# Two-block expert steps and a values product in two passes, in an attention and expert kernel

## What was changed

The values product of all heads after the first batch uses a stationary tile that holds the high values in one half of its columns and the low values in the other; it makes two passes (with the high and the low probabilities), and VectorE adds the two halves of the result. In these heads ScalarE normalises unit 2 and VectorE the others, the last unit among them. The lists of items are changed in two places. An expert step makes first all seven products and then all six out tiles; the router rounds go to one a step; the scaling of expert 0's sum and the joining of expert 1's are spread out; GpSimd's and ScalarE's work in a step is put in another order.

```diff
-ON_SCALAR = (0, 3)
+ON_SCALAR, ON_SCALAR_LATER = (0, 3), (2,)
-ORDERS = ["g g g S0 S1 P0p g S2 P1p T0 g g g T1 S3 g g T2 g g T3",
-          "g g S0 g P0p S1 g S2 g g g T0 P1p g S3 g T1 g g T2 T3"]
+ORDERS = ["g g g S0 S1 P0p g S2 P1p T0 g g T1 S3 g g T2 g g T3",
+          "g g S0 g P0p S1 g S2 g g g T0 P1p g S3 g T1 g T2 g T3"]
-COLUMNS = [(1, 6), (2, 6), (2, 12), (3, 6), (4, 6), (4, 12), (5, 6), (6, 6)]
+COLUMNS = [(1, 3)] + [(r + 1, 0) for r in range(1, SINKHORN)]
...
+        def x_under(i, j, k):
+            (q0, q1), r0 = HALVES[k], HD * (1 - j % 2)
+            return PS[r0:r0 + HD, out_at(i, k):out_at(i, k) + q1 - q0]
+        def v_split(i, j):
+            if first_batch(i):
+                return VH[:, :, HD:2 * HD], VL[:, :, HD:2 * HD]
+            c = 0 if j % 2 else 2 * HD
+            return VL[:, :, HD:2 * HD], VL[:, :, c:c + HD]
...
 # VectorE, the remainder of the values
-                dve.tensor_tensor(lo, src, hi.bitcast(F32), ALU.subtract).then_inc(s_xl, 1)
+                if first_batch(i):
+                    dve.tensor_tensor(lo, src, hi.bitcast(F32), ALU.subtract).then_inc(s_xl, 1)
+                else:
+                    dve.tensor_tensor(lo, src, hi.bitcast(F32), ALU.subtract).then_inc(s_xr, 1)
+                    dve.wait_ge(s_xr, joined(i, j, k))
+                    dve.tensor_tensor(lo, x_under(i, j, k), lo.bitcast(F32), ALU.add).then_inc(s_xl, 1)
...
 # TensorE, values
-                        passes += [(q, vh, ph), (q, vh, pl), (q, vl, ph)]
+                        if first_batch(i):
+                            passes += [(q, vh, ph), (q, vh, pl), (q, vl, ph)]
+                        else:
+                            passes += [(q, vl, ph), (q, vl, pl)]
...
 # TensorE, one expert step
                 for m in range(NP):
                     if n < STEPS:
                         product(n, n // NUNIT, m)
-                    routing(k, max(2 * m - 1, 0))
-                    if m > 0:
-                        out_tile(k, m - 1)
-                        routing(k, 2 * m)
+                    routing(k, m)
+                for t in range(TPS):
+                    out_tile(k, t)
+                    routing(k, NP + t)
...
 # VectorE, one expert step: u2, u3, the four low parts, z12, z21, and then
+                for t in range(TPS):
+                    add_out(k, s, e, q, t)
+                    routing(k, NP + t)
+                if MERGE < k <= MERGE + TPS:
+                    join(k - MERGE - 1)
```

More of the change, by code:

```diff
@@ L17 @@
+import itertools
 from contextlib import ExitStack
@@ L93 @@
 LO_11, LO_22, LO_12, LO_21 = range(1, 5)
-TILES = [3, 4, 5, 0, 1, 2]
 EARLY_LOGITS = 4
@@ L100 @@
 SPOTS = NP + TPS
-COLUMNS = [(1, 6), (2, 6), (2, 12), (3, 6), (4, 6), (4, 12), (5, 6), (6, 6)]
[L102 to L105, removed]
+COLUMNS = [(1, 3)] + [(r + 1, 0) for r in range(1, SINKHORN)]
+COLUMNS_READ = [(1, 3)] + [(r + 1, 1) for r in range(1, SINKHORN)]
+MAX_TURN, MAX_ROW, MAX_SPREAD, MAX_READ, FIRST_ROWS = (0, 6), (0, 7), (0, 9), (0, 10), (1, 0)
+ROWS_DONE = [FIRST_ROWS] + [(r, 10) for r in range(1, SINKHORN)]
 UNSCALED = 2
@@ L137 @@
 ALONE_ORDER = "S0 T2p T3p S1 S2 P0p S3 T0 P1p T1"
-ON_SCALAR = (0, 3)
+ON_SCALAR, ON_SCALAR_LATER = (0, 3), (2,)
 FIRST_ORDER = "g T0 g g S3 T1 g g g T2 g g T3 g"
-ORDERS = ["g g g S0 S1 P0p g S2 P1p T0 g g g T1 S3 g g T2 g g T3",
-          "g g S0 g P0p S1 g S2 g g g T0 P1p g S3 g T1 g g T2 T3"]
+ORDERS = ["g g g S0 S1 P0p g S2 P1p g T0 g g T1 S3 g g T2 g g T3",
+          "g g S0 g P0p S1 g S2 g g g T0 P1p g S3 g T1 g T2 g T3"]
 NEXT_ORDER = "g g S0 g g S1 P0p g P1p g g S2"
@@ L191 @@
        "turned_lo": (0, 1), "x_lo": (0, 1), "add": (0, 1), "norm": (2, 2), "k_lo": (0, 3),
-       "silu": (1, 1), "value": (1, 1), "gated_lo": (2, 3), "decay": (3, 1),
+       "silu": (1, 1), "value": (1, 1), "gated_lo": (2, 3), "norm_scalar": (3, 3), "decay": (3, 1),
        "q_lo": (0, 1), "v_lo": (2, 2), "g_lo": (1, 1)}
@@ L342, in build @@
         s_score = sem("scores_done"); s_bias = sem("scores_biased"); s_exp = sem("exp_done")
-        s_den = sem("den_done"); s_rec = sem("rec_done"); s_norm = sem("probs_normed"); s_norma = sem("probs_normed_alone")
+        s_den = sem("den_done"); s_rec = sem("rec_done"); s_norm = sem("probs_normed"); s_norma = sem("probs_normed_scalar")
         s_pt = sem("probs_turned"); s_pth = sem("probs_t_hi_done"); s_ptl = sem("probs_t_lo_done")
-        s_pv = sem("values_summed"); s_xh = sem("x_hi_done"); s_xl = sem("x_lo_done")
+        s_pv = sem("values_summed"); s_xh = sem("x_hi_done"); s_xl = sem("x_lo_done"); s_xr = sem("x_rest_done")
         s_rh = sem("route_hi_done"); s_rl = sem("route_lo_done")
@@ L444, in alone_scores, with scalar_units @@
             return first_batch(i) and j < NH
+        def scalar_units(i, j):
+            return ON_SCALAR if alone_scores(i, j) else ON_SCALAR_LATER
         def on_scalar(i, j, u):
-            return alone_scores(i, j) and u in ON_SCALAR
+            return u in scalar_units(i, j)
         def normed(i, j, u):
-            mine = NU - len(ON_SCALAR)
+            mine = [x for x in range(NU) if on_scalar(i, j, x) == on_scalar(i, j, u)]
+            first = len(ON_SCALAR) if on_scalar(i, j, u) else NU - len(ON_SCALAR)
             if alone_scores(i, j):
-                return mine * j + len([x for x in range(u + 1) if x not in ON_SCALAR])
-            return heads(i, j, NU, u + 1) - len(ON_SCALAR) * NH
+                return first * j + mine.index(u) + 1
+            return first * NH + len(mine) * (heads(i, j, 1, 0) - NH) + mine.index(u) + 1
         def k_lo(eng, i, j):
@@ L492, in x_place, with joined @@
                     PS[r0:r0 + HD, out_at(i, k):out_at(i, k) + q1 - q0])
+        def x_under(i, j, k):
[6 more added lines that the diff above has]
+            return VL[:, :, HD:2 * HD], VL[:, :, c:c + HD]
+        def joined(i, j, k):
+            return heads(i, j, 2, k + 1) - 2 * NH
         def x_place_kt(i, c, dst, k):
@@ L658, in step @@
                         sp.wait_ge(s_ea, TPS * k + t + 1)
-                        row = SCT * s + PARTS * TILES[t]
-                        sp.dma_start(out[row:row + PARTS, :], ACC[:, TILES[t], :]).then_inc(s_out, 16)
+                        row = SCT * s + PARTS * t
+                        sp.dma_start(out[row:row + PARTS, :], ACC[:, t, :]).then_inc(s_out, 16)
                 if k + 2 < STEPS:
@@ L722, in g_lo, with w_lo @@
                                    ALU.subtract).then_inc(s_glo, 1)
-            def w_lo(n):
+            def w_lo(n, part):
+                a, b = ((A22, S1), (S1, S4 + 1))[part]
                 pool.wait_ge(s_ws, 4 * n + 4)
[L727 to L730, removed]
+                pool.wait_ge(s_wh, 2 * n + part + 1)
+                pool.tensor_tensor(WL[n % 2][:, a:b, :], WR[n % 2][:, a:b, :],
+                                   WH[n % 2][:, a - A22:b - A22, :].bitcast(F32), ALU.subtract).then_inc(s_wl, 1)
             def u_lo(n):
@@ L767, in work @@
                     pool.wait_ge(s_vhi, heads(i, a, 1, 1))
-                    pool.tensor_tensor(VL[:, :, HD:2 * HD], VRAW[:], VH[:, :, HD:2 * HD].bitcast(F32),
-                                       ALU.subtract).then_inc(s_vlo, 1)
+                    hi, lo = v_split(i, a)
+                    pool.tensor_tensor(lo, VRAW[:], hi.bitcast(F32), ALU.subtract).then_inc(s_vlo, 1)
                 piece = weight_piece(i, kind, a, b)
@@ L773, in work @@
                 if lag == 0 and kind == "W" and b == 2:
-                    w_lo(a)
+                    w_lo(a, 0)
+                    w_lo(a, 1)
                 if lag == 1 and kind == "W" and b == 3:
@@ L791, in step @@
                 if k + 2 < STEPS:
-                    w_lo(k + 2)
+                    w_lo(k + 2, 0)
+                if k + 1 < STEPS:
+                    z22(k + 1)
+                if k + 2 < STEPS:
+                    w_lo(k + 2, 1)
                 if k + 1 < STEPS:
                     u_lo(k + 1)
-                    z22(k + 1)
                 if x_stage(k):
@@ L845, in v_hi @@
                 need(act, s_pv, heads(i, j, 2, 0))
-                act.activation(VH[:, :, HD:2 * HD], VRAW[:], ACT.Copy).then_inc(s_vhi, 1)
+                act.activation(v_split(i, j)[0], VRAW[:], ACT.Copy).then_inc(s_vhi, 1)
             def x_hi(i, j, k):
@@ L909, in work @@
                     exps(i, a, b)
-                if kind == "S" and on_scalar(i, a, b) and lag == 3:
+                if kind == "S" and on_scalar(i, a, b) and behind(i, lag, "norm_scalar"):
                     norm_alone(i, a, b)
@@ L963, in hidden_hi, with scale @@
             def hidden_hi(n):
+                scaled = iter(range(TPS if n == MERGE + 1 else 0))
+                def scale():
+                    for t in itertools.islice(scaled, 1):
+                        acc_scaled(t)
+                scale()
                 hi(n, 0, 0, bank(0, TH), s_m, NP * n + P2)
+                scale()
```

(64 more changed lines are left out.)

## The computation

```python
# attention with decay: 4 batches, 8 heads, 576 positions, head size 64
cum = np.cumsum(np.log(np.clip(f, 1e-4, 1.0)), axis=-1)
scores = q @ k.T / 8 + cum[:, None] - cum[None, :]         # causal mask, then softmax
attn = exp(scores - max) / (sum + 1e-9)
x = attn @ v                                               # 2304 tokens x 512
# gated layer, 512 -> 1536 -> 512
x = (silu(x @ w_gate) * (x @ w_val)) @ w_out
# 8 experts, 512 -> 1024 -> 512, every token through all of them
P = np.exp(x @ moe2_w_gate - max)
for _ in range(8):                                         # router rounds
    P /= P.sum(1, keepdims=True) + 1e-9
    P /= P.sum(0, keepdims=True) + 1e-9
    P *= N / E
out = sum(P[:, e:e + 1] * (np.maximum(x @ w1[e], 0.0) @ w2[e]) for e in range(8))
```

## Where the time went without the edit

| | before |
|---|---|
| median of 3 runs | 2243.33 us (2243.18 to 2244.76) |
| the profiled execution | 2242.89 us, span 2241.1 us |
| TensorE busy | 2198.1 us (98%), 12570 matmuls |
| VectorE busy | 1546.1 us (69%) |
| ScalarE busy | 972.3 us (43%) |
| GpSimd busy | 1211.9 us (54%) |
| chain that ended last | PE 94%, POOL 3%, DVE 1% |

### Its profile

One profiled execution on the slowest core, in us unless ns is written; L12 is line 12 of the kernel. 1 busy time (PEld: TensorE's weight loads), 2 busy tenths in 40 slices (PEclk: granted clock), 3 DMA queues, 4 the chain that ended last, 5 costly groups with the idle time before them and its releaser, 6 DMA issues.

```text
span 2241.1 us, 34710 instructions
## 1 busy us (share of the span) xinstructions
PE 2198.1 (98%) x12570; PEld 2018.5 (90%) x12570; DVE 1546.1 (69%) x3317; ACT 972.3 (43%) x1908; POOL 1211.9 (54%) x985
## 2 busy tenths in 40 slices
PE   6799999999999999999999999999999999999999
PEld 5699999999999888888889898988888888888998
DVE  6678788788766777666667666666667666666665
ACT  7756565556543334333343333333343333333332
POOL 7766666666456445454455544445466454545443
PEclk9799999999999999999999999999999999999999
DMA  5333333333321121212222221222212222121221
GB/s 152 87 110 103 107 113 113 106 110 107 98 76 39 48 73 60 76 57 76 65 68 75 86 76 57 76 70 62 76 57 76 91 70 75 57 76 57 76 71 62
DMA packets 142010, 178.57 MB, mean 80 GB/s; under 512 B 10448, under 2 KB 112848, under 8 KB 138768
## 3 DMA queue, kind: packets, MB, share of 16 engines
q1 hardware_dynamic: 141840, 176.36, 25.9%
HBM read 171.53 MB, written 4.79 MB: 79 GB/s over the span
## 4 chain that ended last, share of the span: by engine, by line
PE 94%; POOL 3%; DVE 1%; issue 1%; ACT 1%; DMA 0%; POOLq 0%; SPq 0%; DVEq 0%; ACTq 0%
PE psum L1347 58%; PE psum L1490 31%; PE psum L1418 3%; PE psum L1396 2%; POOL decay L700 1%; POOL qk_split L461 0%; POOL qk_split L714 0%; POOL decay L708 0%; POOL v_lo L768 0%; POOL g_lo L721 0%; DMA neg_cum_rows<-neg_cum 0%; DMA w_pieces<-w_expert 0%; PE psum L1539 0%; ACT probs L817 0%; ACT qk_split L841 0%
## 5 line engine op out<-in xcount | busy, mean ns | idle before, releaser
L729 POOL TENSOR_TENSOR w_pieces_lo<-w_pieces,w_pieces_hi 128x768 fp32r<-128x768 f32 x192 | 406.8, 2141 | 730.8 <-DVE w_pieces L1159 730.8
L1280 DVE SCALAR_TENSOR_TENSOR acc<-psum,route_p,acc 128x512 f32<-128x512 f32 x516 | 385.9, 749 | 241.5 <-PE psum L1347 240.6
L1347 PE MATMUL psum<-u_hi,hidden_lo 128*128 128x512 f32 x1152 | 457.4, 397 | 0.0
L1347 PE MATMUL psum<-u_lo,hidden_hi 128*128 128x512 f32 x1152 | 454.9, 395 | 0.0
L1490 PE MATMUL psum<-x_pieces_hi,w_pieces_hi 128*128 128x384 f32 x1344 | 449.5, 334 | 0.0
L1490 PE MATMUL psum<-x_pieces_hi,w_pieces_lo 128*128 128x384 f32 x1344 | 449.1, 334 | 0.0
L1347 PE MATMUL psum<-u_hi,hidden_hi 128*128 128x512 f32 x1152 | 448.0, 389 | 0.0
L951 ACT ACTIVATE hidden_hi<-z 128x384 fp32r<-128x384 f32 x288 | 149.0, 524 | 415.7 <-DVE z L1249 207.1
L871 ACT ACTIVATE w_pieces_hi<-w_pieces 128x768 fp32r<-128x768 f32 x192 | 183.4, 955 | 245.8 <-DMA w_pieces<-w_expert 204.2
L1490 PEld LDWEIGHTS psum<-x_pieces_hi,w_pieces_hi 128*128 128x128 f32 x1344 | 252.5, 188 | 23.9
L1490 PE MATMUL psum<-x_sums_lo,w_pieces_hi 128*128 128x384 f32 x768 | 258.2, 336 | 0.0
(11 more groups left out here) (134 smaller groups left out, 4109.2 us busy)
## 6 DMA issues: line engine op xcount, KB each, us to landing
w_pieces<-w_expert SPq DMA_DIRECT2D x192, 256.0 KB, 3.1
u_raw<-w_expert SPq DMA_DIRECT2D x96, 512.0 KB, 4.7
g_raw<-w_gated SPq DMA_DIRECT2D x24, 1024.0 KB, 5.0
qk_raw<-qk SPq DMA_DIRECT2D x64, 288.0 KB, 4.3
g_raw<-w_gated SPq DMA_DIRECT2D x24, 512.0 KB, 3.5
neg_cum_rows<-neg_cum SPq DMA_DIRECT2D x32, 288.0 KB, 4.4
out<-acc SPq DMA_DIRECT2D x18, 256.0 KB, 3.4
v_raw<-v_main SPq DMA_DIRECT2D x32, 128.0 KB, 3.0
```

Of the source, the lines that this page charges most:

```text
L729: pool.tensor_tensor(WL[n % 2][:, a:b, :], WR[n % 2][:, a:b, :], WH[n % 2][:, a - A22:b - A22, :].bitcast(F32), ALU.subtract).then_inc(s_w ...
L1280: dve.scalar_tensor_tensor(out=acc, in0=y, scalar=p, in1=acc, op0=ALU.mult, op1=ALU.add)\
L1347: last = pe.matmul(out_ap, a, b, start=start and i == 0, stop=stop and i == len(passes) - 1)
```

## Expected

The prediction took TensorE to bound the kernel in both changed places. 2243.3 - 19.7 + 3 = 2226.6 us, moved to 2225 by a small gain at fewer switches of width; range 2215 to 2234.

## On the chip

Run time went down by 1.1%.

The changed kernel takes 2219.24 us (median of 4 runs, 2219.21 to 2219.36), the kernel before 2243.55 us beside it: a ratio of 0.9887, 95% interval 0.9875 to 0.9899. That is 24.3 us less. The prediction said 2225 us, 18 us less.

What follows compares the result with a forecast made beforehand.

Steps and rivals of the forecast that it cites:

- In the expert stage there is nothing to win: Expert stage: same 78 matmuls a step, 0.2 us each, 15.6 us a step without a gap; no change expected.
- unless alternating widths costs something: Expert stage: exception to no gain; a small gain at fewer switches of width would move 2226.6 to 2225 us.
- Seven matmuls a head fewer, 19.7 us, all on the path: Values product, 24 heads after the first batch: two passes for three, 168 matmuls of 0.117 us out, about 19.7 us less.
- 3 us come back as waits: Attention stage: the longer value chain and one item order with less between values and next turn give back 3 us.
- One list has one gated product less: Attention item lists: one order has one gated product less between the values and the next turn; part of the 3 us.
- VectorE's chain of hidden parts ends in time: Expert stage: VectorE's hidden parts must end inside the block of out tiles; its 65% share leaves room; no change expected.
- The feared 0.4 us of waiting a step, 38 us in all: Expert stage: late hidden parts, three banks too few, 95 steps wait; about 2262 us; slower was given 0.07.

## Looking back

### Why the prediction was right in its range and wrong in two of its terms

**The main cause.** The gain of 24.3 us has two halves. With the new order of the expert steps alone, and the values product in three passes, the kernel takes 2231.95 us, 12.1 us less than before. It comes from fewer changes of matmul width. A run is a stretch of matmuls of one width, and a distance is the time from one start to the next: a run of 512-column matmuls (out tiles) begins with distances of 224 to 236 ns, 231.5 ns on average, and settles at 226.7 ns only at the tenth. Before, products of 384 columns cut the runs off after six, so no out tile reached the settled distance. With one run of each width in a step, the extra over the settled distances (226.7 ns, and 173.3 ns for products) falls from about 200 ns a step (6 x 29 for out tiles, 6 x 4.5 for products) to about 80 (40 and 28 for the two beginnings, 12 scattered later in the run); 120 ns in 94 steps are 11.3 us, and the stretch from first product to last out tile became 11.1 us shorter. With the out tiles of the old alternating order cut to the products' 384 columns, the median distance at every place of a run was 173 to 174 ns. The rest, 12.3 us in the traces, comes from the attention stage with its values product.

**"In the expert stage there is nothing to win": wrong.** The prediction read 200 busy of 200 us as a queue without slack and divided it by the count, 0.2 us a matmul. Both are true, and hide that the matmuls of 512 columns stood 231.5 ns apart on average, where 226.7 was to be had. It named the way ("unless alternating widths costs something") and gave it 1.6 us; it measured 11 to 12. So the step that failed is the term for the expert stage, put at 1.6 us without a row to size it. The trace before had six out matmuls in 1.39 us, 232 ns each. What was lacking is a steady distance to hold them against, and no run of out tiles before was long enough to show one; the uneven distances inside the runs could have raised the question.

**"Seven matmuls a head fewer, 19.7 us, all on the path": right.** Measured by the distances of starts in the stage, all values matmuls of the 24 heads took 62.0 us before and 40.5 us after: 21.5 us. The prediction had taken the cost of the passes over 256 columns for all of them.

**"3 us come back as waits": a third of what came back.** The stage became 12.3 us shorter, not 21.5, so 9.2 us came back. TensorE's busy time between 109 and 604 us fell from 493.1 to 486.6 of 495 us. With the additions of the second half left out (488 and 422 ns a head, 22 us of VectorE's time in all), the kernel took 2215.18 us, 4.1 us less; its stage was 6.1 us shorter in the trace, and TensorE's turns (its matmuls that transpose the probabilities) waited neither for the low parts of the probabilities turned before nor for the remainder of the values. So about half to two thirds of what came back belongs to these additions. Their duration was costed right, 0.91 us a head; their place was not. In the changed kernel's trace VectorE is nowhere idle for more than 0.2 us from one such addition, at 298.66 us, to a low part of the turned probabilities, done at 303.11 us, and TensorE's next turn waits 1.01 us for that. Whether the load or the longer chain weighs more was not tried apart.

The other 3 us are, by the waits, three of 1.05 us for the addition of gated pieces, and they have a cause of their own: ahead of that addition VectorE's low part of a gated value took 3.65 us, where it took 0.44 us undisturbed, and it ended only behind the last of three GpSimd instructions. One of the three (start, duration; "x2" is two instructions in a row):

```profile
397.60 3.65 DVE L1153 TENSOR_TENSOR gated_lo<-gated_raw,gated_hi 128x288 fp32r<-128x288 f32 x1
401.17 0.81 DVE L1132 TENSOR_TENSOR x<-psum,x 128x288 f32<-128x288 f32 x2
...
397.03 1.42 POOL L736 TENSOR_TENSOR qk_split<-qk_raw,qk_split 128x576 fp32r<-128x576 f32 x1
398.42 2.51 POOL L743 TENSOR_TENSOR g_lo<-g_raw,g_hi 128x512 fp32r<-128x512 f32 x2
...
401.67 0.40 PE L1379 MATMUL psum<-xh,g_hi 128*128 128x288 f32 x1 [1.05 <-DVE x L1132]
```

With the old lists of items no such low part takes over 1.22 us there and these waits are gone, but ten waits for the remainder come instead, and the time is the same, 2219.36 us.

**"One list has one gated product less": a misreading.** The product is moved from behind the turn to ahead of it. The 3 us that the prediction drew from it were a guess of the right sign for another reason.

**"VectorE's chain of hidden parts ends in time": right.** Hidden parts are what VectorE makes of the products for the next step's out tiles. The feared 0.4 us of waiting a step, 38 us in all, did not come: TensorE shows 200.00 of 200 us, though 93 of VectorE's hidden parts did take longer than before (below). The prediction's terms missed in opposite directions, about 10 us more from the expert stage and 4 us less from attention (12.3 us instead of 16.7). That the time still lay in its range is in part luck.

### What to carry to other kernels

A stretch that shows TensorE 100% busy can still be slower than it need be, here by 231.5 against 228.1 ns for a matmul of 512 columns, on average over all places of a run before and after: hold the distance of starts against the distance late in a long run of the same shape, place by place. Where matmuls of two widths share an engine, long runs of each are worth trying, and a copy with both widths made equal tells whether the width or the alternation costs. When passes are bought with work on an engine that is 80% busy, count on its place in that engine's queue as well as on its duration.

### What the runs showed of the hardware

- After a change of width the distances are uneven for up to nine matmuls, and in 87 runs of out tiles alike within about 1 ns at each of these places. A run of products pays some 26 ns behind 36 out matmuls (85 runs of 42 products; the table's average, 28 ns, holds a few stray ones), but 4.5 ns behind six. Which part of the engine makes this was not tried.
- The Trainium skill, "TensorE: Matmul & The Clock Gate", section "Back-to-back issue gap", gives the columns divided by 2.4 GHz plus 2.5 ns for an isolated distance, which makes 215.8 ns for 512 columns, and about 131 ns at 512 columns for a sustained stream of weight loads and matmuls. The trace agrees with neither for these float32 parts, each with its weight load, at a granted clock of 1.00: 226.7 ns at 512 columns and 173.3 ns at 384, and the measurement decides.
- A low part of the hidden layer on VectorE (384 elements) that reads two inputs from SBUF, the on-chip memory, took 0.55 us with GpSimd idle and 1.87 us beside GpSimd's work on the weights. One that reads one of its inputs from PSUM, where TensorE leaves its sums, took 0.56 us in the midst of a GpSimd instruction of 2.40 us. Start and duration, the first three lines from the kernel before, the last two from the changed one:

```profile
1303.64 0.55 DVE L1254 SCALAR_TENSOR_TENSOR hidden_lo<-z,hidden_hi 128x384 fp32r<-128x384 f32 x1
...
1301.26 0.56 DVE L1254 SCALAR_TENSOR_TENSOR hidden_lo<-psum,hidden_hi 128x384 fp32r<-128x384 f32 x1 [0.82 <-ACT hidden_hi L951]
...
1299.49 2.40 POOL L734 TENSOR_TENSOR u_lo<-u_raw,u_hi 128x1024 fp32r<-128x1024 f32 x1
...
1297.80 1.87 DVE L1294 SCALAR_TENSOR_TENSOR hidden_lo<-z,hidden_hi 128x384 fp32r<-128x384 f32 x1
...
1296.85 2.40 POOL L751 TENSOR_TENSOR w_pieces_lo<-w_pieces,w_pieces_hi 128x1024 fp32r<-128x1024 f32 x1
```

  The long one ends at 1299.67 us, 0.42 us behind GpSimd's instruction, which ends at 1299.25 us. The Trainium skill, "SBUF — State Buffer", section "SBUF: two separate sides", says that VectorE with two SBUF inputs and a GpSimd instruction that reads SBUF need the same pair of ports, and that whichever starts first holds it for its whole instruction while the other is blocked. The trace agrees: 93 of 384 hidden parts (14 before) were so delayed by the new place of GpSimd's work, and each ended 0.41 to 0.42 us behind the GpSimd instruction. It cost nothing there: TensorE waits for no instruction from 820 us to its last out tile. The waiting VectorE instruction does not always come next: the three of 3.65 us in the attention stage waited out three GpSimd instructions in a row.
